# Second mixture: the 64-token tile's h is turned by transposes and its halves are added on VectorE; VectorE's selects are written out

**Trace summary.** How to read it: one execution, slowest core, us unless ns; L and a number is a source line. 1 busy time by engine, 2 the same in 40 slices (tenths; PEclk the granted TensorE clock), 3 DMA queues, 4 the chain that set the end, 5 groups by cost and what they waited for, 6 DMA issues and landing times.

```text
span 1467.1 us, 23013 instructions
## 1 busy us (share of the span) xinstructions
PE 1297.8 (88%) x7648; PEld 1045.3 (71%) x7648; DVE 978.7 (67%) x2319; ACT 438.3 (30%) x785; POOL 387.7 (26%) x323
## 2 busy tenths in 40 slices
PE   5988816899999999999996249999899989999996
PEld 4877715788788888888885136777677767777885
DVE  1566595567677776777777787787678768776420
ACT  1655531222222222222221112323232423232421
POOL 1244334956533360751000010111111211111110
PEclk9989857999999999999998569999999999999998
DMA  9999126696514151451110313141414141413100
GB/s 217 246 253 314 58 69 221 199 384 227 157 45 143 60 159 48 154 152 44 39 36 23 114 30 126 44 137 44 137 44 137 45 137 37 144 44 136 44 29 18
DMA packets 70897, 172.18 MB, mean 117 GB/s; under 512 B 11624, under 2 KB 30136, under 8 KB 70144
## 3 DMA queue, kind: packets, MB, share of 16 engines
q1 hardware_dynamic: 46576, 108.61, 24.9%
q0 software_dynamic: 12112, 39.87, 8.5%
q10 hardware_dynamic: 12096, 22.19, 4.8%
HBM read 129.42 MB, written 41.23 MB: 116 GB/s over the span
## 4 chain that ended last, share of the span: by engine, by line
PE 72%; DVE 11%; DMA 6%; POOL 5%; issue 4%; ACT 1%; SPq 1%; POOLq 0%; DVEq 0%; ACTq 0%
PE bank L740 50%; PE bank L758 4%; PE bank L815 4%; POOL w_lo L577 3%; PE o_ps L702 2%; PE bank L871 2%; DMA xst<-x_rows,tok_i 2%; PE bank L813 2%; DMA x_sorted<-xst 1%; PE bank L805 1%; PE kv_ps L668 1%; DMA v_sb<-in_v 1%; POOL w_hi L575 1%; DVE xrow L1192 1%; PE qt_ps L690 1%
## 5 line engine op out<-in xcount | busy, mean ns | idle before, releaser
L1361 DVE SCALAR_TENSOR_TENSOR bank<-bank,factor,wg2b 128x512 f32<-128x512 f32 x336 | 254.7, 758 | 10.4
L1341 DVE TENSOR_TENSOR hT_lo<-bank,hT_hi 128x512 fp32r<-128x512 f32 x150 | 96.5, 685 | 171.6 <-ACT hT_hi L1073 169.9
L1026 ACT ACTIVATE h<-bank 128x512 f32<-128x512 f32 x166 | 99.2, 599 | 324.5 <-PE bank L740 320.7
L740 PE MATMUL bank<-w_hi,xT_hi 128*128 (+1 forms) x600 | 177.8, 419 | 6.2 <-POOL w_lo L577 2.6
L632 POOL DMA_INDIRECT xg<-y_rows,gat_i x40 | 40.5, 1012 | 530.5 <-DVE sca_i L1482 397.1
L740 PE MATMUL bank<-w_lo,xT_hi 128*128 (+1 forms) x600 | 176.6, 410 | 0.0
L740 PE MATMUL bank<-w_hi,xT_lo 128*128 (+1 forms) x600 | 169.5, 404 | 0.0
L740 PE MATMUL bank<-w_hi,hT_hi 128*128 (+1 forms) x600 | 160.5, 410 | 5.2 <-DVE score L1364 3.7
L740 PE MATMUL bank<-w_lo,hT_hi 128*128 (+1 forms) x600 | 159.2, 402 | 0.0
L740 PE MATMUL bank<-w_hi,hT_lo 128*128 (+1 forms) x600 | 155.7, 398 | 0.0
L577 POOL TENSOR_TENSOR w_lo<-w_sb,w_hi 128x1024 fp32r<-128x1024 f32 x56 | 134.3, 2399 | 4.5
(11 more groups left out here) (258 smaller groups left out, 1891.9 us busy)
## 6 DMA issues: line engine op xcount, KB each, us to landing
w_sb<-in_moe_w SPq DMA_DIRECT2D x112, 512.0 KB, 6.2
y_rows<-y ACTq DMA_DIRECT2D x43, 256.0 KB, 2.9
x_sorted<-xst SPq DMA_DIRECT2D x41, 260.0 KB, 5.2
xg<-x_sorted ACTq DMA_DIRECT2D x41, 260.0 KB, 2.7
k_sb<-in_k SPq DMA_DIRECT2D x16, 576.0 KB, 15.2
v_sb<-in_v SPq DMA_DIRECT2D x16, 576.0 KB, 17.6
q_sb<-in_q SPq DMA_DIRECT2D x8, 1152.0 KB, 20.9
x_rows<-xrow POOLq DMA_DIRECT2D x16, 576.0 KB, 6.1
```

Source lines behind the costliest of these rows:

```text
L740: mm = pe.matmul(ps, a[:, i % chunks, :], b[:, i % chunks, cols], start=(i == 0), stop=(i == 3 * chunks - 1))
L1026: act.activation(h[:, half * HALF:(half + 1) * HALF], h_ps[half][:, :], ACT.Copy if short else ACT.Relu).then_inc(s_h, 1)
L1341: dve.tensor_tensor(hT_lo[:, half * 4:(half + 1) * 4, :].rearrange("p a b -> p (a b)"), th_ps[half][:, :], hT_hi[:, half * 4:(half + 1) * ...
L1361: ch.link(dve.scalar_tensor_tensor(out=prod_ps[:, :], in0=y1_ps[t % 2][:, :], scalar=factor[:, t:t + 1], in1=wg2b[:, e, :], op0=ALU.mult, ...
```

**Timings so far.**

- time, median of 3 runs: 1471.27 us (1468.6 to 1473.19)
- the profiled execution: 1468.89 us, its span 1467.1 us
- PE busy: 1297.8 us (88%)
- DVE busy: 978.7 us (67%)
- ACT busy: 438.3 us (30%)
- POOL busy: 387.7 us (26%)
- mean granted clock of TensorE: 0.932
- chain that ended last: PE 72%, DVE 11%, DMA 6%, POOL 5%, issue 4%

**Task.**

```python
def _moe2_ref(x, w_gate, w1, w2):      # x 4608 x 512, w1 8 x 512 x 1024, w2 8 x 1024 x 512
    N, D = x.shape
    E = w_gate.shape[1]
    cap = N // E
    logits = x @ w_gate
    order = np.argsort(-logits.flatten())
    assigned = -np.ones(N, dtype=np.int64)
    counts = np.zeros(E, dtype=np.int64)
    for idx in order:
        tok, e = (int(idx) // E, int(idx) % E)
        if assigned[tok] >= 0 or counts[e] >= cap:
            continue
        assigned[tok] = e
        counts[e] += 1
    ...
    for e in range(E):
        mask = assigned == e
        h = np.maximum(x[mask] @ w1[e], 0.0)
        out[mask] = h @ w2[e]
```

**Change tried.** The 64-token tile's h is turned by the same transposes as any other tile's. ScalarE copies the turned upper half of each tile half out of PSUM, VectorE adds the lower half to it, takes the maximum with zero as the high part, and the rest as the low part. VectorE's step of this tile is due one point earlier (2 in place of 3). The loop over the selects on VectorE is written out as eight selects.

```diff
-        windows.append(("h", g, FIRST_AT[g] + 3, SECOND_AT[g] + (-1 if g == 0 else 7)))
+        windows.append(("h", g, FIRST_AT[g] + (2 if g == 0 else 3), SECOND_AT[g] + (-1 if g == 0 else 7)))
...
+        sumT = xst[1][:, 0:FC * LAST].rearrange("p (c t) -> p c t", t=LAST)
...
-            def h_turned(n, short=False):
+            def h_turned(n):
                 for half in range(2):
                     pe.wait_ge(s_h, n * 2 + 2)
                     for i in range(FC // 2):
-                        if short:
-                            mm = pe.matmul(th_ps[half][:, i * P:i * P + LAST], h[:, half * 4 + i:F:FC], fold[:, :], start=True, stop=True)
-                            continue
                         mm = pe.transpose(th_ps[half][:, i * P:(i + 1) * P], h[:, half * 4 + i:F:FC], ident[:, :])
                     mm.then_inc(s_th, 1)
...
+            def upper_hT(n):
+
+                for half in range(2):
+                    act.wait_ge(s_th, n * 2 + (half + 1))
+                    act.activation(sumT[:, half * 4:(half + 1) * 4, :],
+                                   th_ps[half][:, :].rearrange("p (c t) -> p c t", t=P)[:, :, LAST:2 * LAST], ACT.Copy).then_inc(s_hTu, 1)
...
-                    hT_high(n, short)
+                    if short:
+                        upper_hT(n)
+                    else:
+                        hT_high(n)
...
-                    if short:
-                        four = slice(half * 4, (half + 1) * 4)
-                        dve.scalar_tensor_tensor(out=hT_hi[:, four, LAST:2 * LAST], in0=th_ps[half][:, :].rearrange("p (c t) -> p c t", t=P)[:, :, 0:LAST],
-                                                 scalar=0.0, in1=hT_hi[:, four, 0:LAST].bitcast(F32),
-                                                 op0=ALU.max, op1=ALU.subtract).then_inc(s_hlo, 1)
-                        continue
...
+            def hT_short(n):
...
+                for half in range(2):
+                    t = th_ps[half][:, :].rearrange("p (c t) -> p c t", t=P)
+                    dve.wait_ge(s_hTu, (n - T1) // T2 * 2 + half + 1)
+                    ch.inc(dve.tensor_tensor(sumT[:, half * 4:(half + 1) * 4, :], t[:, :, 0:LAST], sumT[:, half * 4:(half + 1) * 4, :], ALU.add))
+                ch.wait()
+                dve.tensor_scalar(hT_hi[:, :, 0:LAST], sumT, 0.0, None, ALU.max).then_inc(s_hT, 2)
+                dve.wait_ge(s_hT, n * 2 + 2)
+                dve.scalar_tensor_tensor(out=hT_hi[:, :, LAST:2 * LAST], in0=sumT, scalar=0.0, in1=hT_hi[:, :, 0:LAST].bitcast(F32),
+                                         op0=ALU.max, op1=ALU.subtract).then_inc(s_hlo, 2)
...
-            select(0, 0)
-            start = ch.n + ch.base
-            select(1, 1)
-            per = ch.n + ch.base - start
-            with dve.Fori(1, E // 2) as j:
-                ch.enter(j * (2 * per) + (start - per))
-                for u in range(2):
-                    select(j * 2 + u, u)
-                assert ch.n == 2 * per, (ch.n, per)
+            for kk in range(E):
+                select(kk, kk % 2)
```

More of the change, by code:

```diff
@@ L171, in build @@
         ones_h = sb("ones_h", [P, P], F16)
-        fold = sb("fold", [P, LAST])
         own_group = sb("own_group", [GROUP * E, GROUP])
@@ L292, in build @@
         s_yu = sem("upper_y_copied")
+        s_hTu = sem("upper_hT_copied")
         s_yg = [sem(f"y_rows_gathered{i}") for i in range(2)]
@@ L948, in phase @@
                             searches(kk, SECOND_AT[vv] + i)
-                    h_turned(n, short)
+                    h_turned(n)
             for n in range(STEPS):
@@ L1064, in upper_y, with hT_high @@
                 act.activation(upper, y_ps[LAST:2 * LAST, :], ACT.Copy).then_inc(s_yu, 1)
-            def hT_high(n, short=False):
+            def hT_high(n):
                 for half in range(2):
                     act.wait_ge(s_th, n * 2 + (half + 1))
-                    if short:
-                        act.activation(hT_hi[:, half * 4:(half + 1) * 4, 0:LAST],
-                                       th_ps[half][:, :].rearrange("p (c t) -> p c t", t=P)[:, :, 0:LAST], ACT.Relu).then_inc(s_hT, 1)
-                        continue
                     act.activation(hT_hi[:, half * 4:(half + 1) * 4, :].rearrange("p a b -> p (a b)"), th_ps[half][:, :],
                                    ACT.Copy).then_inc(s_hT, 1)
+            def upper_hT(n):
[3 more added lines that the diff above has]
+                                   th_ps[half][:, :].rearrange("p (c t) -> p c t", t=P)[:, :, LAST:2 * LAST], ACT.Copy).then_inc(s_hTu, 1)
             def weights_high(kk, u, pieces):
@@ L1217, in _ @@
                     blocks_of = ident[0:GROUP * E, 0:GROUP * E].rearrange("p (g e) -> p g e", e=E)
-                    ch.inc(dve.tensor_tensor(fold[:, :], ident[:, 0:LAST], ident[:, LAST:2 * LAST], ALU.add))
                     ch.inc(dve.tensor_reduce(own_group[:, :], blocks_of, AX, ALU.add))
@@ L1330, in rows_low, with hT_low @@
                                   xT_hi[:, :, :].rearrange("p a b -> p (a b)").bitcast(F32), ALU.subtract).then_inc(s_xlo, 1)
-            def hT_low(n, short=False):
+            def hT_low(n):
                 for half in range(2):
                     dve.wait_ge(s_hT, n * 2 + (half + 1))
-                    if short:
-                        four = slice(half * 4, (half + 1) * 4)
-                        dve.scalar_tensor_tensor(out=hT_hi[:, four, LAST:2 * LAST], in0=th_ps[half][:, :].rearrange("p (c t) -> p c t", t=P)[:, :, 0:LAST],
-                                                 scalar=0.0, in1=hT_hi[:, four, 0:LAST].bitcast(F32),
-                                                 op0=ALU.max, op1=ALU.subtract).then_inc(s_hlo, 1)
-                        continue
                     dve.tensor_tensor(hT_lo[:, half * 4:(half + 1) * 4, :].rearrange("p a b -> p (a b)"), th_ps[half][:, :],
@@ L1432, in duties @@
                     tile = kk * T2 + g
-                    if kind == "h" and not (fixed and tile == 0):
-                        hT_low(T1 + tile - 1, g == 0)
+                    if kind == "h" and g == 0 and not (fixed and tile == 0):
+                        hT_short(T1 + tile - 1)
+                    elif kind == "h" and not (fixed and tile == 0):
+                        hT_low(T1 + tile - 1)
                     elif kind == "x" and not (fixed and tile == NT2 - 1):
@@ L1611, in _ @@
                 duties(E - 1, 1, n, DUTIES)
-            hT_low(T1 + NT2 - 1, True)
+            hT_short(T1 + NT2 - 1)
             halves_added(E - 1, 1)
```

**Outcome.** The kernel now needs 2.5% less time.

With the change the kernel takes 1432.28 us (median of 4 runs, 1430.17 to 1440.55) against 1471.55 us for the kernel before (4 runs, 1468.6 to 1473.19). The ratio is 0.9746, 95% interval 0.9703 to 0.9788: faster by 2.5%. The prediction was 1437 us, range 1430 to 1448.

The account below looks back on a forecast made before the run. The prediction took TensorE to set the pace in the second mixture, with VectorE, ScalarE and GpSimd waiting. Savings of 19.3 + 1.4 + 14.3 - 1 = 34 us gave 1437 us, range 1430 to 1448.

Parts of the forecast that it names:

- The turn, 2.76 us in each of seven tiles: Turn of the 64-token tile's h: eight transposes (1.04 us) replace the 3.80 us fold on TensorE, saving 19.3 us in all.
- The tail, 1.4 us: Eighth 64-token tile: from start of turn to next product some 3.4 us instead of 4.82 us, 1.4 us saved.
- The jumps of VectorE's loop, 14.3 us: VectorE's two back edges: written-out selects keep ahead of TensorE, saving 7.2 us twice, idle and fallen clock included.
- The 1 us taken off for late answers of VectorE: 64-token tiles: VectorE, with about 1.2 us more work each, answers the search just in time; 1 us allowed in all.
- The way to the other side, 1493 us: Written-out selects fetched no faster: VectorE pauses about 6 us in six selects, late answers add 14 us; chance of slower 0.02.

**Why the prediction was right, and where it was off.**

The kernel became 39.3 us faster (1471.55 to 1432.28 us) where 34 us were forecast. The main cause is the turn of the 64-token tile's h by transposes: 23.8 of the 38.7 us between the two traces. Of these, 19.6 us lie in the stretch of the later seven experts, by which a kernel with only the selects written out was longer than the changed one, and 4.2 us around the first 64-token tile, where no loop was. Some 19.3 us of the 23.8 are TensorE's shorter turn, and some 4.5 us are falls of its clock that no longer come. The loop over VectorE's selects gave 13.6 us. The remaining 1.2 us came before the changed part and are none of its doing; between six traces this earlier part differs by 6.5 us, so the whole time agrees with any sum no better than that.

**The turn, 2.76 us in each of seven tiles: right.** The step said that TensorE's time in the turn comes back whole, since products stand on both sides of it. Sixteen fold records took 3.80 us, eight transposes 1.04 us. The time per expert was measured between ScalarE's copies of the upper half of each 64-token tile's y. Between the kernel with only the selects written out, where the fold stayed, and the kernel after, it differs by 2.76, 2.80, 2.81 and 2.75 us in the four intervals where nothing else happened (1 to 2, 2 to 3, 4 to 5, 5 to 6). Making the eight transposes twice added 0.9 us per expert, so time in the turn is time of the kernel. The Trainium skill, "TensorE: Matmul & The Clock Gate", Terms, says that trn2 has a transpose mode four times faster for float32. The trace agrees in kind: 0.13 us for a transpose of 128 columns beside 0.475 us for a full float32 product of 64 columns.

**The tail, 1.4 us: right in the part that was summed.** The sum had 4.82 us from the start of the last turn to the next product, and some 3.4 us with the change; 3.44 us were measured, with TensorE's idle longer (2.40 in place of 1.02 us). Its single steps were less exact and made up for each other: ScalarE's copies ended 0.42 us behind the transposes and not 0.9, while the gaps between VectorE's steps, some 0.1 us each, were left out.

**The jumps of VectorE's loop, 14.3 us: right, 13.6 measured.** In the kernel before VectorE stood still 6.15 and 6.10 us at its two back edges, and TensorE idled 8.0 us in all and then worked at a fallen clock. The clock's share was put at 3.1 us an edge and came to 2.8. Writing out only the selects took 6.82 and 6.79 us off the two intervals with an edge and at most 0.11 us off any other. Putting the loop back into the changed kernel brought back pauses of 5.74 and 6.31 us and lengthened the two intervals by 5.5 and 6.9 us. The Trainium skill, "Runtime: NRT & Kernel Launch", Instruction fetch mechanics, says that a taken branch to a target outside the window already fetched stalls until it is fetched, while straight code is prefetched. The trace agrees as far as it goes: the pauses stand at the edges only, none stands before the same instruction in the written-out kernels, and in each of the four pauses (two before, two with the loop put back) lies one load of instructions on DMA queue 14, which has 42 loads with the loop and 32 or 33 without. That these loads are VectorE's, and that they fill the pause, it does not show.

**The sum lacked a term: the fold let TensorE's clock fall.** The prediction priced the fold, the float32 product that turned h, by its own duration. In the kernel before, the granted clock fell from full speed (2.4 GHz) to 0.50 (1.2 GHz) behind the first, the seventh and the eighth fold, with no idle of TensorE before it in the first two cases and 1.02 us in the third, the tail; behind the first it stood at 0.50 for at least 2 us, and four products took 2.06 us in place of 1.18. Each fall cost 1.4 to 1.6 us: by the same comparison the interval 6 to 7 shrank by 4.26 us where the turn gives 2.8, the interval 7 to 8 by 2.96 where the tail's start gives 1.4, and the stretch around the first tile by 4.2 where the turn gives 2.8. That is 4.5 us. The first of them is measured directly too: with the selects written out and the fold kept that stretch had no fall and took 28.01 us, against 29.41 us with the fall. In that same kernel the clock fell behind the seventh and eighth fold again. In four kernels with transposes it fell in one turn of 32, at a tail, behind 2.40 us of idle. This makes the fold the likely cause of most falls; what in it the clock reacts to was not tried, and neither was a turn by transposes as long as the fold (the longest was 1.94 us, with no fall behind any of eight).

**The 1 us taken off for late answers of VectorE: wrong in its cause.** The prediction feared that VectorE, with 1.2 us more work in each 64-token tile, would answer TensorE's search late. It answers in time: TensorE never waits for it there, and in the tile looked at the result is there 0.36 us before TensorE takes it. What was lost is 1.5 us at TensorE's own back edge, once, because the fold no longer hides the jump: in the interval 3 to 4 only 1.28 us came back. That the two sizes lie near each other is luck. Writing out TensorE's loop removed the idle and 1.64 us of the interval.

**The way to the other side, 1493 us, did not open.** It had VectorE stand still about 6 us in each of the six selects, as if written-out code came no faster than a jump. All selects of the written-out kernels run without a pause at their start.

Together, in the two traces: 2.8 us in each of seven turns less 1.5 for the jump, 1.4 for the tail, 4.5 for the clock, 13.6 for the loop and 1.2 from ahead make 38.8 us, against 38.7 measured. The forecast of 34 us came near because its three main terms were right; the clock's 4.5 us, which it did not have, are most of what it fell short.

**What to carry to other kernels.**

A loop's back edge costs what the jump takes on that engine less what the engines behind it have in store, and more where it lets TensorE's clock fall: here some 6.1 us of pause became 4.0 us of idle and 2.8 us of a fallen clock. Look at the first instruction of a round for an idle that nothing released, and write the loop out where it reaches the engine that sets the pace. Shortening work in front of a back edge can expose a jump that the work had hidden, so look for a new idle there afterwards. A full float32 product that only moves and adds data was dear here in its own time (3.80 us against 1.04), and probably in the clock behind it too (5 of 16 times): turn by transposes and add on an engine that waits.

**What the runs showed of the hardware that was not expected.**

- The granted clock fell to 0.50 behind turns in which TensorE counts as busy 2.00 of 2.00 us: behind 5 of 16 folds (float32 products of 64 columns, 0.475 us each). The Trainium skill, "TensorE: Matmul & The Clock Gate", What's actually happening, says that a monitor sets the clock by how busy TensorE was recently. The rows show the fall with TensorE occupied throughout in three of the five cases.
- A jump of TensorE's loop left 1.39 us of idle behind eight transposes of 0.13 us each (1.05 us), 1.68 us behind sixteen (1.94 us), and none behind eight fold products of 0.475 us each (3.80 us). So twice the time in the turn did not hide more of it. What does was not tested.
- A profile's releaser for an idle can be an unrelated event: 1.39 us were put down to ScalarE's `w_hi` and went away when TensorE's own loop was written out.
- The same instructions before the changed part took several us more or less from run to run: the last turn ahead of the first 64-token tile started at 929.58 to 936.07 us in six traces whose later intervals agree to about 0.1 us where the code is the same and the clock does the same.
